# Three attention products of a linear-attention and two-MoE kernel, each split into four products of 32 weight columns

## The edit

Each of the three products is made as four, over 32 columns of the weights at a time, and each of the four writes 32 partitions of the output. The state update also streams 48 columns for each half of the partitions in place of 96 for all: a head's rows are multiplied with that head's values only, and the other half of its 96 columns, which nobody reads, is no longer written.

```diff
@@ -51,6 +51,9 @@
     OFFSET[_name] = _at
     _at += _w
 CONSTS = _at
+
+
+TILE = 32
 
 
 ROW_RING, RAW, EY_RING = 4, 3, 4
@@ -199,6 +202,8 @@
         ey_scaled = sem("ey_scaled")
         rows_out = [sem(f"rows_out{n}") for n in range(EY_RING)]
 
+        COLUMN_TILES = [slice(TILE * j, TILE * (j + 1)) for j in range(P // TILE)]
+
         def passes(w_hi, w_lo, x_hi, x_lo):
             return (w_hi, x_hi), (w_hi, x_lo), (w_lo, x_hi)
 
@@ -374,6 +379,7 @@
 
             u, s = un(b, c), c % 2
             pe.wait_ge(v_in[s], landed(b, c))
+            values = vals[:, s, :]
             if c < CHUNKS - 1:
                 pe.wait_ge(kt_copied, st(b, c))
                 if not early:
@@ -385,21 +391,25 @@
                 elif u:
                     pe.wait_ge(state_ready, u)
                 for pr in range(PAIRS):
-                    mm = pe.matmul(u_b[:, 2 * HD * pr:2 * HD * (pr + 1)], kt[:, pr, :],
-                                   vals[:, s, 2 * HD * pr:2 * HD * (pr + 1)], start=True, stop=True)
+                    for d in COLUMN_TILES:
+                        h = 2 * pr + d.start // (P // 2)
+                        mm = pe.matmul(u_b[d, HD * h:HD * (h + 1)], kt[:, pr, d], values[:, HD * h:HD * (h + 1)],
+                                       start=True, stop=True)
                 mm.then_inc(u_ready, 1)
             pe.wait_ge(masked_ready, 2 * (u + 1))
             if c:
                 pe.wait_ge(sprime_ready, (CHUNKS - 1) * b + c)
             for pr in range(PAIRS):
                 if c:
-                    pe.matmul(y_b[:, 2 * HD * pr:2 * HD * (pr + 1)], qhat[:, s, pr, :], sprime[:, pr, :],
-                              start=True, stop=False)
+                    for t in COLUMN_TILES:
+                        pe.matmul(y_b[t, 2 * HD * pr:2 * HD * (pr + 1)], qhat[:, s, pr, t], sprime[:, pr, :],
+                                  start=True, stop=False)
                 for half in range(2):
                     h = 2 * pr + half
-                    mm = pe.matmul(y_b[:, HD * h:HD * (h + 1)], masked[:, half, pr, :],
-                                   vals[:, s, HD * h:HD * (h + 1)], start=(c == 0),
-                                   stop=(half == 1 or c == 0))
+                    for t in COLUMN_TILES:
+                        mm = pe.matmul(y_b[t, HD * h:HD * (h + 1)], masked[:, half, pr, t],
+                                       values[:, HD * h:HD * (h + 1)], start=(c == 0),
+                                       stop=(half == 1 or c == 0))
             mm.then_inc(y_ready, 1)
 
         def pe_turn_x(pe, b, c, to=xt_b):
```

## What the kernel has to compute

```python
for t in range(S):                       # 768 steps, head_dim 48, 4 batches, 8 heads
    state = alpha[:, :, t, :, None] * state + np.einsum('bhd,bhe->bhde', k[:, :, t], v[:, :, t])
    y[:, :, t] = np.einsum('bhd,bhde->bhe', q[:, :, t], state)
x = attn_out.transpose(0, 2, 1, 3).reshape(3072, 384)
x = _moe_ref(x)                          # rms norm, silu(x @ w_gate) * (x @ w_val) @ w_out
out = _moe2_ref(x)                       # top-1 of 8 experts, relu(x @ w1[e]) @ w2[e], scaled
```

## Baseline

| | before |
|---|---|
| median of 3 runs | 910.45 us (910.3 to 910.67) |
| profiled execution, its span | 910.5 us, 908.6 us |
| TensorE products: busy, share, count | 887.5 us, 98%, 5812 |
| TensorE weight loads: busy, share, count | 859.7 us, 95%, 5812 |
| VectorE, ScalarE, GpSimd busy | 522.3, 321.2, 277.9 us |
| mean granted TensorE clock | 0.991 |
| state update, line 388: loads | 160 |
| carried-state product, line 396: loads | 160 |
| masked product, line 400: loads | 384 |

### Its profile

The page is one execution under the profiler, slowest core; times in us unless marked ns, Lnnn a source line. Parts: engine busy times, 40 slices in busy tenths (PEclk is TensorE's granted clock), DMA queues, the critical chain, the costliest instruction groups (busy, mean ns, idle before and its releaser), DMA issues. The chain is left out here.

```text
span 908.6 us, 14804 instructions
## 1 busy us (share of the span) xinstructions
PE 887.5 (98%) x5812; PEld 859.7 (95%) x5812; DVE 522.3 (57%) x1057; ACT 321.2 (35%) x539; POOL 277.9 (31%) x279
## 2 busy tenths in 40 slices
PE   6899999999999999999999999999999999999997
PEld 4699999999999999999999999999999999999997
DVE  6698157246427507606614623927957767868762
ACT  2253122213212213212222221225456555656642
POOL 2445224315404504513331520330134133232301
PEclk9899999999999999999999999999999999999999
DMA  8633103103102202200210000055657666757730
GB/s 314 245 123 114 35 10 106 44 1 105 54 3 79 79 1 64 66 29 30 85 44 10 27 1 3 25 222 247 231 213 263 238 263 253 300 216 279 285 117 22
DMA packets 23611, 110.03 MB, mean 121 GB/s; under 512 B 3482, under 2 KB 11694, under 8 KB 18676
## 3 DMA queue, kind: packets, MB, share of 16 engines
q1 hardware_dynamic: 19428, 98.03, 29.4%
q0 software_dynamic: 3968, 10.84, 3.2%
q10 hardware_dynamic: 144, 0.20, 0.1%
HBM read 99.59 MB, written 10.83 MB: 122 GB/s over the span
## 5 line engine op out<-in xcount | busy, mean ns | idle before, releaser
L464 PE MATMUL bank<-xnt_hi,wgv_hi 128*128 128x384 f32 x576 | 198.9, 345 | 0.8 <-issue 0.5
L464 PE MATMUL bank<-xnt_hi,wgv_lo 128*128 128x384 f32 x576 | 193.6, 336 | 0.0
L464 PE MATMUL bank<-xnt_lo,wgv_hi 128*128 128x384 f32 x576 | 193.3, 336 | 0.0
L818 POOL TENSOR_TENSOR hid_lo<-h,hid_hi 128x384 fp32r<-128x384 f32 x96 | 99.5, 1037 | 305.2 <-ACT hid_hi L557 296.7
L731 DVE TENSOR_TENSOR sig<-bank,sig 128x384 f32<-128x384 f32 x96 | 53.2, 554 | 184.5 <-ACT sig L561 182.5
L464 PEld LDWEIGHTS bank<-xnt_hi,wgv_hi 128*128 128x128 f32 x576 | 108.9, 189 | 1.7 <-issue 0.8
L464 PEld LDWEIGHTS bank<-xnt_lo,wgv_hi 128*128 128x128 f32 x576 | 108.8, 189 | 0.0
L464 PEld LDWEIGHTS bank<-xnt_hi,wgv_lo 128*128 128x128 f32 x576 | 108.6, 189 | 0.0
L1559 POOL DMA_INDIRECT out<-ey,row_token x31 | 42.2, 1363 | 208.5 <-DVE ey L1478 197.1
L494 PE MATMUL bank<-wo_hi,hid_lo 128*128 128x400 f32 x288 | 99.5, 345 | 0.0
L561 ACT ACTIVATE sig<-bank 128x384 f32<-128x384 f32 x96 | 47.3, 492 | 147.4 <-PE bank L464 147.4
(11 more groups left out here) (196 smaller groups left out, 1658.6 us busy)
## 6 DMA issues: line engine op xcount, KB each, us to landing
w_raw<-w SPq DMA_DIRECT2D x38, 1536.0 KB, 9.9
unit<-qka SPq DMA_DIRECT2D x24, 768.0 KB, 4.8
x_rows<-y SPq DMA_DIRECT2D x24, 192.5 KB, 3.5
vals<-v SPq DMA_DIRECT2D x24, 192.0 KB, 2.3
y<-wo_turned SPq DMA_DIRECT2D x4, 576.0 KB, 4.3
landing<-wg SPq DMA_DIRECT2D x3, 768.0 KB, 5.4
landing<-wv SPq DMA_DIRECT2D x3, 768.0 KB, 6.4
landing<-wo SPq DMA_DIRECT2D x3, 576.0 KB, 3.7
```

What stands on the lines that cost most here:

```text
L464: mm = pe.matmul(gv_bank(k)[w][:, 0:STEP_N], wp[:, w, k, kc, :], xp[:, h, kc, :], start=(kc == 0 and n == 0), stop=(kc == KC - 1 and n == 2))
L818: pool.tensor_tensor(hid_lo[:, k, :], h32[:, k % 2, :], hid_hi[:, k, :].bitcast(F32), ALU.subtract)\
```

## On the chip

Change in run time: -2.1%.

| | before | after |
|---|---|---|
| median | 910.46 us (910.30 to 910.67, 4 runs) | 891.96 us (887.31 to 892.73, 4 runs) |
| ratio | | 0.9785, 95% interval 0.9772 to 0.9798 |
| profiled execution, its span | 910.5 us, 908.6 us | 892.73 us, 890.8 us |
| mean granted TensorE clock | 0.991 | 0.986 |

A forecast was written before the change was run, and what follows sets the result against it. TensorE's loads were taken to bound the three products' stage, 79.6 us. Afterwards 45 us of loads and products plus 12 us of mode changes make 57 us, 22 us less: 888 us, range 874 to 931.

The forecast's parts named there:

- loads bound the stage before: In the three products' stage, TensorE's loads follow without a gap, 113 ns each, and the products stream behind them.
- The price at which nothing is gained: Break-even for one load and product in the changed stage: (79.6 - 12.2) / 2,816 = 24 ns.
- 16 ns for a pair: Expected pace of the changed stage's loads and products, set by instruction issue: 45 + 12 = 57 us, kernel 888 us.
- this sum: Streaming in four column groups side by side: 544 x 44 ns plus 160 x 87 ns, 38 us, kernel 881 us.
- The way to the other side: Column groups share one load path: 2,816 x 31 ns + 12.2 us = 99.5 us, kernel 930 us; slower given 0.41.
- The cost of changing the mode: Entering and leaving column groups around the stage, 0.25 and 0.26 us: 24 x 0.51 us = 12.2 us added.
- what is saved or added reaches the end: VectorE and ScalarE wait for the three products, not the reverse, so the whole 22 us saving shows in kernel time.
- 57 us: Forecast time of the three products after the change: 45 us of loads and products plus 12 us of mode changes.
- 79.6 us: Time the three products' loads took before the change: 704 loads x 113 ns.
- 25 ns that were estimated for 32 columns: Duration of a 32-column load, estimated from 16-column loads of 104 ns and 128-column ones of 192, 0.79 ns a column.

## Looking back

### Why the prediction was right, and which terms were off

**The main cause.** TensorE's column groups load weights and multiply side by side. With the same 32-column products made one group after the other the kernel took 958.47 us, against 891.96 with the groups in turn and 910.46 before; a full unit (one batch's 128 steps, with all three products) took 5.86, 1.82 and 3.49 us. Of the 1.67 us gained in a unit, 0.32 go to the state update's fewer columns: with all 96 streamed the unit took 2.14 us. Before, a load of 128 columns every 113 ns set the pace. After, each group needs only a 32-column load for a product, loads on the four groups start 6 to 7 ns apart in the trace, and a round of four takes as long as one group needs to stream: 42 to 43 ns for 48 columns, 82 to 83 for 96.

Of this the Trainium skill says, in "TensorEngine Tiling (Array Packing)", section "Tiling Modes", that "Different tiles can execute LdWeights and Matmul in parallel"; the trace agrees: 1.82 us with the groups in turn, 5.86 with one after the other. In "TensorE: Matmul & The Clock Gate", Part 3, one sentence says that loads overlap products in flight "only when row_grp differs". The trace does not agree with that sentence: all four groups use the same 128 rows here, and 110 ns loads start 10 ns apart on average amid the products.

**Point by point.** That loads bound the stage before, at 113 ns each, held. The price at which nothing is gained was put at 24 ns for a pair of load and product; a pair came out well below it, at 1.82 us / 128 = 14 ns.

The forecast took 16 ns for a pair, because the taking of instructions would set the pace. That reason was wrong. Streaming sets it: with the full 96 columns in the state update, at the same count of instructions, the unit grew from 1.82 to 2.14 us. The prediction had worked out streaming too, at 44 and 87 ns by the mean durations of a 96- and a 384-column product, and that was good to about 5% (42 to 43 and 82 to 83); but it set this sum, 38 us for the products and 881 us for the kernel, aside.

The way to the other side that was named, one load path for all groups at 31 ns a load and 930 us, did not come about: with two groups of 64 columns a unit took 2.19 us, where one path would have taken 3.5.

The cost of changing the mode, that is of passing from the whole array to column groups and back, was put at 0.51 us a unit and came to about 0.3. The loads did wait 0.25 us on entry, but the gate products ahead were still streaming: that gate stretch grew by 0.09 us (3.22 to 3.31), the one behind the stage by 0.04 (3.21 to 3.25), and within the 1.82 us some 0.15 are left over beside the streaming, 8 x 42 ns for the state update and 4 x 0.33 us for the pairs of heads.

The step that failed is "what is saved or added reaches the end". It was argued that VectorE and ScalarE wait for these products and not the reverse. That held, but for 0.7 us, while the products were slow; with the fast ones TensorE waited for VectorE, stood still twice inside the stage, and was granted half its clock behind two standstills. The account of the 17.8 us between the two profiled spans, stretch by stretch from the first product of one stage to that of the next:

| | us |
|---|---|
| the stage in the 21 units among gate products, without pauses | -32.2 |
| two pauses for code inside the stage (1.80 and 2.35) | +4.2 |
| two gate groups that waited for `xn` in the first step | +3.1 |
| two gate groups at half clock after a standstill | +3.1 |
| mode changes, as far as they lengthen the gate stretches beside the stage | +2.6 |
| the rest: 0.7 up to the first of these 21 units, 0.7 behind the last | +1.4 |

*Code.* The stage now runs 256 loads and products in 1.82 us, and twice in the loop TensorE stood in the middle of it for 1.5 and 2.1 us, while a piece of 16 KB came in on its instruction queue or had just come in. With 72 idle instructions that shift the code, both pauses went and the kernel took 886.36 us: 5.6 us less, about the two pauses and the 1.6 us of half clock behind the second. So they hang on where the code lies, and are read here as waits for code.

*VectorE.* In the first step it also splits the incoming weights, and `xn`, the normalised rows, stands behind that. The timeline of VectorE in the changed kernel:

```profile
58.08 1.75 DVE L668 TENSOR_TENSOR wgv_lo<-landing,wgv_hi 128x1536 fp32r<-128x1536 f32 x1
59.75 0.16 DVE L612 TENSOR_TENSOR whole<-khat,unit 128x4 f32<-128x4 f32 x1
59.94 0.18 DVE L615 RECIPROCAL inv_whole<-whole 128x4 f32<-128x4 f32 x1
60.15 1.61 DVE L623 TENSOR_TENSOR_SCAN qhat<-unit,inv_whole 128x128 f32<-128x128 f32 x4
61.68 0.69 DVE L646 TENSOR_TENSOR state<-bank,sprime 48x192 f32<-48x192 f32 x2
62.41 0.62 DVE L654 SCALAR_TENSOR_TENSOR xn<-bank,rinv,rms_sb 128x384 f32<-128x384 f32 x1
```

VectorE has hardly a gap there, and TensorE waited 2.24 us for `xn` in place of 0.69:

```profile
62.45 0.55 PE L418 MATMUL bank<-con,xn 128*128 128x128 f32 x3 [0.69 <-DVE xn L644]
```

```profile
63.08 0.76 PE L428 MATMUL bank<-con,xn 128*128 128x128 f32 x3 [2.24 <-DVE xn L654]
```

Of the 1.55 us more, 0.92 come from TensorE, which was done earlier, and 0.63 from VectorE, which made `xn` in the same order as before but later, after the first three units had run 0.7 us late. This is read from the trace alone; no run took that work off VectorE.

*Clock.* Both stretches at 0.50 of the clock that are new between 40 and 530 us followed a standstill of TensorE, of 2.24 and 2.06 us; two others, of 1.30 us up to 79.6 us and of 1.52 us up to 215.3 us, were followed by none. No run changed the clock alone. The four runs of the changed kernel spread over 5 us, the fastest at a mean granted clock of 0.990, the others at 0.985 to 0.988.

*The first three units.* The gain was counted in 24 units, but the three at the start gained almost nothing (2.81 to 2.66, 6.86 to 6.84, 3.73 to 3.79 us): there the longest wait of TensorE for GpSimd grew from 3.2 to 5.0 us, and 1.9 us of waiting for a DMA were new.

So 57 us was predicted for what 79.6 us had been, a saving of 22. With the mode changes beside it counted in, the stage saved 29.6 us in the 21 units, and 11.8 us were given back by things that the sum did not hold. That the total came close is luck: the two errors ran against each other.

### What to carry to other kernels

Where small products stand behind their weight loads, cutting the weights into column groups and going round the groups product by product lets the loads run side by side; the order is everything (5.86 against 1.82 us a unit). The pace is then what one group streams, so two groups may do: two gave 891.11 us and four 891.96. A burst of this kind can run out of code, as it seems to have done here, and overtake the engines that feed it, so look in the trace for new waits of TensorE, and for a lower clock behind each.

### What was not expected of the hardware

- Four loads on four column groups started 6 to 7 ns apart, far closer than the 25 ns that were estimated for 32 columns, at the 0.79 ns a column by which loads of 16 and of 128 columns differ.
- Two pauses of 1.5 and 2.1 us went when 72 instructions that do nothing were put ahead of them, worth 5.6 us of the kernel's time, though none of the work changed.
- The column group of a product decides whether its neighbour overlaps it: where the order went from one group to the next, products overlapped that stood 42 or 83 ns apart within the group.
